# Attention and two feed-forward layers on one core: K and Q arrive transposed, and scores run a turn ahead

**Profile.** How to read it: one execution, slowest core, us unless ns; L and a number is a source line. 1 busy time by engine, 2 the same in 40 slices (tenths; PEclk the granted TensorE clock), 3 DMA queues, 4 the chain that set the end, 5 groups by cost and what they waited for, 6 DMA issues and landing times.

```text
span 2607.2 us, 38013 instructions
## 1 busy us (share of the span) xinstructions
PE 2552.3 (98%) x14418; PEld 2102.8 (81%) x14418; DVE 1514.6 (58%) x2293; ACT 992.4 (38%) x1722; POOL 1611.4 (62%) x1329
## 2 busy tenths in 40 slices
PE   7889999999999999999999999999999999999998
PEld 6668878888778888888888888888887888888887
DVE  3554554544666555555566566665666665656665
ACT  4653422322434334433343333333334333333333
POOL 2385410200477777777767777777679677776776
PEclk8899999999999999999999999999999999999999
DMA  9665544334276666666665555545555565455553
GB/s 216 155 223 218 209 167 157 145 146 169 86 270 237 258 234 231 250 253 255 237 252 221 202 209 187 223 179 208 196 201 200 189 214 217 183 210 202 191 221 118
DMA packets 190061, 530.42 MB, mean 203 GB/s; under 512 B 55544, under 2 KB 124088, under 8 KB 170680
## 3 DMA queue, kind: packets, MB, share of 16 engines
q1 hardware_dynamic: 168792, 517.43, 54.1%
q10 hardware_dynamic: 21088, 10.55, 1.6%
HBM read 367.41 MB, written 160.60 MB: 203 GB/s over the span
## 4 chain that ended last, share of the span: by engine, by line
PE 90%; POOL 3%; DVE 2%; issue 2%; ACT 2%; SPq 0%; DMA 0%; ACTq 0%; DVEq 0%; POOLq 0%
PE bank L1025 45%; PE bank L1124 22%; PE bank L1102 19%; POOL X L762 1%; PE bank L933 1%; POOL H L886 1%; PE bank L963 1%; PE bank L987 1%; PE bank L975 0%; ACT X L1361 0%; SPq L621 0%; DVE tmp L1759 0%; DMA W<-w_kept 0%; PE bank L997 0%; PE bank L1002 0%
## 5 line engine op out<-in xcount | busy, mean ns | idle before, releaser
L1025 PE MATMUL bank<-X,W 128*128 128x512 f32 x5550 | 1396.5, 390 | 8.3 <-POOL X L762 2.3
L1025 PEld LDWEIGHTS bank<-X,W 128*128 128x128 f32 x5550 | 1038.7, 188 | 232.6 <-issue 7.2
L886 POOL TENSOR_TENSOR H<-tmp,H 128x512 fp32r<-128x512 f32 x448 | 578.0, 1303 | 309.5 <-ACT H L1571 309.4
L1124 PE MATMUL bank<-H,W2n 128*128 128x512 f32 x2688 | 682.0, 389 | 2.7 <-POOL H L886 2.5
L1834 DVE TENSOR_TENSOR Y<-Y,bank 128x512 f32<-128x512 f32 x752 | 496.7, 682 | 293.7 <-PE bank L1124 293.6
L1124 PEld LDWEIGHTS bank<-H,W2n 128*128 128x128 f32 x2688 | 504.2, 188 | 109.1 <-POOL H L886 3.8
L1571 ACT ACTIVATE H<-tmp 128x512 fp32r<-128x512 f32 x448 | 275.2, 628 | 460.7 <-DVE tmp L1864 236.0
L1102 PE MATMUL bank<-W,hid 128*128 128x512 f32 x1536 | 385.1, 389 | 0.7 <-POOL W L734 0.7
L1102 PEld LDWEIGHTS bank<-W,hid 128*128 128x128 f32 x1536 | 288.2, 188 | 61.0 <-POOL W L734 1.1
L762 POOL TENSOR_TENSOR X<-Y,X 128x1024 fp32r<-128x1024 f32 x30 | 79.6, 2661 | 365.7 <-ACT X L1361 365.6
L1811 DVE SCALAR_TENSOR_TENSOR Y<-bank,gate,Y 128x512 f32<-128x512 f32 x224 | 167.1, 747 | 167.6 <-PE bank L1102 166.5
(11 more groups left out here) (123 smaller groups left out, 2018.8 us busy)
## 6 DMA issues: line engine op xcount, KB each, us to landing
W<-w_kept SPq DMA_DIRECT2D x88, 1792.0 KB, 11.5
W2n<-w2n_kept SPq DMA_DIRECT2D x64, 1536.0 KB, 8.3
w_kept<-W SPq DMA_DIRECT2D x44, 1792.0 KB, 8.2
raw<-in_moe_w_dram SPq DMA_DIRECT2D x64, 512.0 KB, 4.4
w2n_kept<-W SPq DMA_DIRECT2D x32, 1024.0 KB, 8.0
w2n_kept<-tmp SPq DMA_DIRECT2D x64, 512.0 KB, 8.2
W2n<-w2n_kept SPq DMA_DIRECT2D x64, 256.0 KB, 3.0
W<-w_kept SPq DMA_DIRECT2D x12, 1024.0 KB, 9.1
```

The lines of the kernel that those rows point to most:

```text
L886: nc.gpsimd.tensor_tensor(H[:, pos, 1], hidden_at(k, pos), H[:, pos, 0].bitcast(F32), ALU.subtract).then_inc(h_lo, 1)
L1025: last = nc.tensor.matmul(into[:, :], W1[:, c % 2, ws, w_slot, kc, :], X[:, pos, xs, kc, :], start=(start and kc == 0 and n == 0), stop=(k ...
L1124: last = nc.tensor.matmul(b_half[pair][half][:, :], W2n[k % 2][:, a, blk, half * P:(half + 1) * P], H[:, h, b, :], start=(q in (0, 5) and ...
```

**Starting point.**

- time, median of 3 runs (lowest to highest): 2609.35 us (2607.41 to 2611.52)
- profiled execution: own time, span: 2608.89 us, 2607.2 us
- busy over the span: TensorE, VectorE, ScalarE, GpSimd: 98%, 58%, 38%, 62%
- chain that ended last: TensorE 90%
- attention: last scores: between 140 and 150 us

**Task.**

```python
# attention: B=4, heads=8, S=768, head_dim=64, 8 memory keys; chunk 32, left 16, right 8
for c in range(S // 32):
    keys = [mem_k, k[16 before the chunk : 8 after it]]        # 64 keys at most
    scores = q_c @ keys.T / sqrt(64);  a = softmax(scores);  out_c = a @ values
x = out laid out as (3072, 512)
x = ((x @ w_a) * (x @ w_b)) @ w_out                            # 512 -> 1536 -> 512
P = gate: exp(x @ w_gate - max), 8 rounds of row and column scaling
out = sum over e of P[:, e] * (relu(x @ w1[e]) @ w2[e])        # 8 experts, 512 -> 1024 -> 512
```

**Change tried.** kernel() lays out K.T and Q.T (memory keys in their places) as one array of 12 thirds, and the windows of V as one array of 24 quads; a third and a quad each come by one transfer (the first third by two). No transposes of K and Q and no copies of them are left on the chip. Scores have two pairs of banks, and TensorE computes those of r+1 right behind transposed P of r-1. Maxima, differences and quotients are one instruction over two banks, the exponentials one instead of three, with the scale in them. The builds of weights and X begin at other turns. The core of the diff:

```diff
+    THIRDS = B * TH
+    BLK = CHUNK + MEM
+    KTH = 2 * QUAD // CHUNK * BLK + KEYS - BLK
+    QTH = 2 * QUAD
+    KQN = HP * (KTH + QTH)
+    KS = 4
     VS = 3
...
-            Kr = sb("Kr", [P, TH, HEADS, 2, HD], F32, first)
-            Qr = sb("Qr", [P, TH, HEADS, 2, HD], F32, first)
-            Mk = sb("Mk", [MEM, HEADS, HD], F32, first)
-            KT0 = sb("KT0", [P, HP, KCOLS], F32, first)
-            QT0 = sb("QT0", [P, HP, S], F32, first)
+            sb("X_first", [P, NP - 2, 2, 2, TB], F32, first)
+            KQ3 = sb("KQ3", [P, KQN], F32, first)
         X = sb("X", [P, NP, 2, 2, TB], F32R)
-        with ExitStack() as first:
-            sb("W1_first", [P, 2, NP, 2, P], F32, first)
-            Kq = sb("Kq", [P, THIRDS, 2, HEADS, HD], F32, first)
         W1 = sb("W1", [P, 2, 2, NP, 2, P], F32R)
         with ExitStack() as first:
-            QT1 = sb("QT1", [P, HP, S], F32, first)
...
-        bank = [ctx.enter_context(nc.psum_tensor(f"bank{i}", [P, 512], F32)) for i in range(8)]
-        b_s, b_t, b_pt, b_o, b_ot = bank[0:2], bank[2:4], bank[4], bank[5:7], bank[7]
+        banks = ctx.enter_context(nc.psum_tensor("banks", [P, 8, 512], F32))
+        bank = [banks[:, i, :] for i in range(8)]
+        b_s, b_pt, b_o, b_ot = (banks[:, 0:2, :], banks[:, 2:4, :]), bank[4], banks[:, 5:7, :], bank[7]
...
+        def kq_place(i):
+            return (i + 1) % KS
...
+            def load_kq(i):
+                if i >= KS:
+                    sp.wait_ge(a_s, 2 * (i - KS) + 2)
+                at = kq_place(i)
+                if i == 0:
+                    sp.dma_start(KQ[at][0:64, :], kq[i, 0:64, :]).then_inc(s_kq[at], 16)
+                else:
+                    sp.dma_start(KQ[at][:, :], kq[i]).then_inc(s_kq[at], 16)
...
+                sp.dma_start(Vw[:, r % VS].rearrange("p c h d -> p (c h d)"), vw[r]).then_inc(s_v[r % VS], 16)
...
-            put_rows(0)
-            load_first(KU, 1)
+            load_kq(0)
             load_v(0)
-            load_first(QU, 1)
-            load_first(KU, 2)
+            load_kq(1)
             load_v(1)
-            load_first(QU, 2)
             load_v(2)
-            for b in range(1, B):
-                put_rows(b)
+            load_kq(2)
+            load_kq(3)
             for r in range(VS, R):
                 load_v(r)
-                if r == G - 1:
+                if r % 2 == 1 and r // 2 + 3 < THIRDS:
+                    load_kq(r // 2 + 3)
+                if r == G + 1:
...
             for r in range(R):
                 if edge(r):
                     clear(r)
-                for b, kind, m, j in QUAD_UNITS[r + 1] if r + 1 < R else ():
-                    if kind != MK and j == 0:
-                        side_by_side(b, kind, m)
-                if r == G + 1:
+                if r == G + 2:
                     up_sums(0)
-                if r == G + 2:
+                if r == G + 3:
                     up_lo(0, (0, 1))
-                if r == G + 3:
+                if r == G + 4:
+                    operand_lo(0, 0, 0)
+                if r == G + 5:
+                    first_sum(1)
+                if r == G + 6:
+                    first_sum(3)
+                if r == G + 7:
+                    operand_lo(0, 0, 1)
+                if r == G + 8:
+                    first_sum(2)
+                if r == G + 9:
                     up_lo(0, (2, 3))
-                if r == R - G:
-                    operand_lo(0, 0, 0)
-                    first_sum(1)
-                    first_sum(3)
+                if r == G + 10:
                     up_sums(1)
-                if r == R - G + 1:
-                    operand_lo(0, 0, 1)
-                    first_sum(2)
-                    up_lo(1)
-            for i in range(2, len(X_POOL)):
-                operand_lo(0, 0, i)
+                if r == G + 11:
+                    operand_lo(0, 0, 2)
+                if r == G + 12:
+                    up_lo(1, (0, 1))
+                if r == G + 13:
+                    operand_lo(0, 0, 3)
+                if r == G + 14:
+                    up_lo(1, (2, 3))
+            operand_lo(0, 0, 4)
...
             def scores(r):
-                b, g = r // G, r % G
-                kt, qt = KT[b % 2], QT[b % 2]
-                pe.wait_ge(a_tc, units_for(r))
-                if r > 0:
-                    pe.wait_ge(a_sub, 2 * r)
+                i = r // 2
+                at = kq_place(i)
+                kt = KQ[at][:, 0:HP * KTH].rearrange("p (h n) -> p h n", h=HP)
+                qt = KQ[at][:, HP * KTH:KQN].rearrange("p (h n) -> p h n", h=HP)
+                pe.wait_ge(s_kq[at], 16 * (i // KS + 1))
+                if i == 0:
+                    pe.wait_ge(s_kq_half, 16)
+                if r > 1:
+                    pe.wait_ge(a_sub, r - 1)
                 for hp in range(HP):
                     for c in range(4):
                         for f in range(2):
-                            rows, at, col = slice(64 * f, 64 * f + 64), g * QUAD + c * CHUNK, (4 * g + c) * BLK
-                            last = nc.tensor.matmul(b_s[f][32 * c:32 * c + 32, hp * KEYS:(hp + 1) * KEYS],
-                                                    qt[rows, hp, at:at + CHUNK], kt[rows, hp, col:col + KEYS],
-                                                    start=True, stop=True)
+                            rows, of = slice(64 * f, 64 * f + 64), r % 2 * 4 + c
+                            last = nc.tensor.matmul(b_s[r % 2][32 * c:32 * c + 32, f, hp * KEYS:(hp + 1) * KEYS],
+                                                    qt[rows, hp, of * CHUNK:(of + 1) * CHUNK],
+                                                    kt[rows, hp, of * BLK:of * BLK + KEYS], start=True, stop=True)
                 last.then_inc(a_s, 1)
...
-                            last = nc.tensor.matmul(b_o[f][32 * c:32 * c + 32, hp * HD:(hp + 1) * HD],
+                            last = nc.tensor.matmul(b_o[32 * c:32 * c + 32, f, hp * HD:(hp + 1) * HD],
...
-            for unit in FIRST_UNITS:
-                transposed(unit)
+            scores(0)
             for r in range(R):
-                scores(r)
                 if r > 0:
                     transpose_p(r - 1)
+                if r + 1 < R:
+                    scores(r + 1)
                 if r > 1:
                     transpose_o(r - 2)
-                for unit in QUAD_UNITS[r][:1]:
-                    transposed(unit)
                 if r > 0:
                     weigh_v(r - 1)
-                for unit in QUAD_UNITS[r][1:]:
-                    transposed(unit)
...
+            act.dma_start(KQ[kq_place(0)][64:P, :], kq[0, 64:P, :]).then_inc(s_kq_half, 16)
...
             def exps(r):
-                act.wait_ge(a_sub, 2 * r + 2)
+                act.wait_ge(a_sub, r + 1)
                 if r > 1:
                     act.wait_ge(a_pt, r - 1)
                     act.wait_ge(a_sum, r - 1)
-                d, p = (t.rearrange("p h f n -> p (h f) n") for t in (Df[:, :, :, :], Pr[:, r % 2]))
-                nc.scalar.activation(p[:, :, 0:CHUNK], d[:, :, 0:CHUNK], ACT.Exp)
-                nc.scalar.activation(p[:, :, CHUNK:WIN], d[:, :, BLK:KEYS], ACT.Exp)
-                nc.scalar.activation(p[:, :, WIN:KEYS], d[:, :, CHUNK:BLK], ACT.Exp).then_inc(a_exp, 1)
+                nc.scalar.activation(Pr[:, r % 2], Df[:, :, :, :], ACT.Exp, scale=SCALE).then_inc(a_exp, 1)
...
+            exps(0)
             for r in range(R):
                 if r > 0:
                     copy_pt(r - 1)
                 if r > 1:
                     x_quad(r - 2)
-                exps(r)
-                for unit in QUAD_UNITS[r]:
-                    unit_copy(unit)
-                for load in QUAD_LOADS[r]:
-                    if load[1] == MK:
-                        load_mem(load[0])
-                    else:
-                        load_third(*load)
-                if r == G + 1:
-                    up_hi(0)
-                if r == R - G:
-                    act.wait_ge(a_tu, B * UNITS)
-                    act.wait_ge(a_s, (B - 1) * G)
-                for pos in ((0,), (), (1, 3), (), (2,), (4, 5))[r - R + G] if r >= R - G else ():
-                    operand_hi(0, 0, pos, None)
-                if r == R - G + 1:
+                if r == G + 2:
+                    up_hi(0, (0, 1))
+                if r == G + 5:
+                    up_hi(0, (2, 3))
+                if r == G + 4:
+                    operand_hi(0, 0, 0, None)
+                if r == G + 7:
+                    operand_hi(0, 0, 1, None)
+                if r == G + 8:
+                    operand_hi(0, 0, 3, None)
+                if r == G + 10:
+                    operand_hi(0, 0, 2, None)
+                if r == G + 11:
+                    operand_hi(0, 0, 4, None)
+                if r == G + 9:
                     up_hi(1, (0, 1))
-                if r == R - G + 3:
+                if r == G + 13:
```

(81 more changed lines are left out.)

**Predicted.** The prediction took the chain from scores to transposes, with the K and Q transposes, to bound the attention turns. Cutting each from 5.8 to 4.0 us over 23 turns gave 41 us less, start about even: 2569 us, range 2556 to 2588.

**Effect.** Faster: a run takes 0.62% less time than it did.

The kernel after takes 2593.26 us (median of 4 runs, 2592.52 to 2594.39), the kernel before 2609.61 us (median of 4): ratio 0.9938, 95% interval 0.9923 to 0.9953, 16.35 us less. The forecast was 2569 us. The profiled execution has a span of 2592.0 us beside 2607.2 us.

The account below looks back on a forecast made before the run.

Parts of the forecast that it names:

- the chain from scores over maxima, differences, exponentials and transposes: Attention stage: no engine is full, so this chain sets a turn, with K and Q transposes and copies in 18 of 24.
- Late turns without transposes take 3.7 us: End of the attention stage before the change: 3.7 us from one transposed P (126.35) to the next (130.01).
- with the waits filled and some turns at a lower clock, 4.0 us: New attention turn: about 3.7 us, taken as 4.0 with X's operands spread over turns and some turns at lower clock.
- TensorE's work of a turn: Attention turn on TensorE: 0.66 us for each transpose (0.60 for the output), 0.85 for scores and for P times V.
- the stalls: TensorE in a new attention turn: stalls near 0.7 us, within a turn of about 3.7 us.
- The clock: Attention turns: some run at a lower clock (0.89 in 60:90), part of the reason for taking 4.0 us.
- Scores a turn ahead fill the wait for the copy of P: Attention turn on TensorE: scores computed a turn ahead fill the 0.5 us wait for the copy of P.
- one instruction for two saves VectorE time: Attention turn on VectorE: three pairs of 0.41 us halves become one instruction each, estimated at 0.7 us.
- The start is about even: Start of the attention stage: 1.2 MB must land before the first scores, so about no gain or loss.
- forecast 41: Gain over the attention turns: 23 x (5.8 - 4.0) = 41 us less.
- The loads have to be held in large rows: Attention stage loads: 27 MB over 95 us need 290 GB/s, held in large rows; 150:160 showed 380 GB/s.
- at 188 GB/s they end the stage late: Strongest counter-case, loads: 30 MB with weights take 160 us, kernel ends near 2615 us; slower was given 0.04.

**Why the forecast of the direction was right and its size wrong.**

**The main cause.** In the attention stage TensorE needs 272 instructions a turn, and they reach it in blocks of 16.4 KB, about 256 instructions. The block is late more often than not: 38.8 us of waits, at 19 places, that no engine and no semaphore releases, beside 24 blocks in 119 us. That is 5.0 us for each block, where the work of a block takes 3.3 us (TensorE busy 79.2 us over 24). Each of these waits ends 1.1 to 1.7 us after a packet of instructions has landed. The change took 304 float32 matmul records of K and Q (608 instructions, 2.4 blocks) and the wait for their copies off TensorE, and this made the turn 0.48 us shorter. With nearly as much work (288 records) put back and all else kept, the kernel took 2610.98 us, ratio to before 1.0003; its turn was 0.59 us longer again. (The turn was then 5.71 us, a little over the 5.60 of before, and the earlier start stayed; that the two total times agree so closely is chance.) It could not gain more, since the turn then met the arrival of blocks.

**No engine is full, so the chain from scores over maxima, differences, exponentials and transposes sets the turn.** This step of the prediction is wrong, and from it the rest went astray. No engine is full, but TensorE's own instruction supply makes it wait, and the chain does not. In the kernel after, all other engines together hold TensorE back for 2.3 us in 119. With scores, VectorE and ScalarE in their old order, which lengthens the chain, the kernel took 2594.55 us. In the kernel before, too, the waits for blocks were the larger: from 12 to 148 us 25.8 us without releaser, against 8.2 us for copies and P, and 17 of its 19 stops of over 0.3 us end 1.3 to 1.7 us after a packet has landed. The longest were:

```profile
PE bank L987 <- issue: 12.2, 11, 2.2
PE bank L963 <- issue: 7.4, 6, 2.1
PE bank L975 <- issue: 6.2, 2, 3.8
PE bank L963 <- ACT KT L1292: 3.3, 2, 2.5
PE bank L987 <- ACT PT L1314: 2.5, 7, 0.7
```

**Late turns without transposes take 3.7 us; with the waits filled and some turns at a lower clock, 4.0 us.** The term that was mis-sized: 5.12 us. TensorE's work of a turn was about right, 3.4 us (79.2 us busy in 119), but the stalls, seen and sized near 0.7 us a turn, are 1.7 us (38.8 / 23). Those late turns had the DMA engines 0.42 to 0.50 busy at 97 to 115 GB/s; the turns of the new kernel had to share them with 27 MB of loads, 0.65 busy at 235 GB/s. With the loads cut to 16 columns the stops at successive blocks ended 3.6 to 4.2 us apart from 43 us on, and the kernel took 2577.47 us. So some 16 us of the missing 24 are traffic in the way of instructions, about 12 of them in shorter waits and 4 in a higher clock. Forecasting the stalls from the quiet end of the stage was the error.

**The clock.** 0.84 in 12:131, where the forecast took the times of the full clock and allowed 0.3 us a turn for a lower one and for the building of X. Four transposes take 1.11 us at 1.2 GHz and 0.66 at 2.4. The low stretches stand behind long stops (0.66 in 80:100, where stops of 3.7 and 4.5 us stand). A further matmul of 512 columns in each turn left it at 0.83.

**Scores a turn ahead fill the wait for the copy of P; one instruction for two saves VectorE time.** Both happen and neither counts: with the orders of before the kernel took 2594.55 us, with two instructions each 2592.43 us. TensorE's waits without releaser were 37.8 and 35.3 us in these two, so what they could free is spent waiting for a block.

**The start is about even.** It gave 5.6 us: the first transposed P starts at 12.69 in place of 18.30 us. The turns gave 23 x (5.60 - 5.12) = 11.0 us, forecast 41. Of these missing 30 us, 26 are the new turn (5.12 in place of 4.0), and nearly 5 the old one, which was 5.60 us and taken as 5.8.

**The loads have to be held in large rows, or else at 188 GB/s they end the stage late.** They came at 235 GB/s, below the 290 asked for, and TensorE waited for a load only before the first turn (1.9 us): they cost time by way of the instructions, a path that the prediction did not have. Rows were no matter: 2400 bytes in place of 9600 took 2593.82 us (shorter ones were not tried). Partitions were: the same bytes in transfers of 64 rows (one partition each) in place of 128 took 2624.72 us. The Trainium skill, page "SBUF — State Buffer", section "Door 1: The DMA port swizzle", says that partitions 0 to 63 and 64 to 127 lie on different ports, so that a transfer on one half reaches 8 of 16. The DMA share of 0.81 at 192 GB/s beside 0.61 at 210 GB/s is in line with it; no run shows the ports themselves. The V windows of the kernel before were of 56 rows for one head of a pair, 0.84 busy at 186 GB/s; how much of the gain is their new form was not tried alone.

**What stays open.** Why a packet of instructions begins late while loads run, and how the arrival of a block and the work in it overlap. Work put into a turn came some two thirds free when it was few instructions (1.0 us with 4 instructions added 0.31 us; 1.5 us with 24 added 0.59 us) and hardly free when it was many (1.2 us with 64: 1.12 us); this would fit instructions as the price, but the short matmuls took longer than meant and went with a granted clock of 0.68, so the two prices are not apart. No kernel with instructions added and no work at all was tried.

**What to carry to other kernels.**

Where a stage issues many small matmuls, look for idle time without a releaser in the middle of a run of like instructions, and count the instructions between two such stops: if the count is constant, and packets of the instruction queue land shortly before the stops end, the stage is held back by instruction blocks. Here half the scores left out or thin loads shortened it by some 16 us each, and a better order of the work by nothing; fewer instructions that were each busy for longer gained nothing either. A time taken from a stretch with few loads does not hold where loads run beside it. Check a part of a change by undoing it on every engine it touches: the scores moved alone seemed worth 19 us, and were worth nothing.

**What the runs showed of the hardware.**

- Blocks of about 256 TensorE instructions. Where the matmuls are small and few loads run, successive stops end 3.5 to 4.2 us apart (work of 2.8 to 2.9 us between those at 3.85). A block takes 5.0 us in the mean with the DMA engines 0.65 busy, 90 / 14 = 6.4 us with them 0.81 busy. In the kernel after a stop ends 1.1 to 1.7 us after a packet has landed.
- 1.2 MB on 128 partitions took 7.4 us to land; the same in two transfers of 64 partitions, issued together, 8.7 us for each half from its issue, with the granted clock in 30:120 down from 0.85 to 0.73.
- 16 matmuls that each fill a 64 x 128 piece of the array (32 records) take 2.0 us, 32 matmuls of 64 x 32 (64 records) 0.86 us: small pieces side by side are the faster here, though they cost twice the instructions.
- One instruction of 512 elements over two banks takes VectorE 0.69 us, two of 256 0.41 us each.
